# Where the layer-2 weights are split between the feed-forward steps, and the last store in four pieces

**Profile.** How to read it: one execution, slowest core, us unless ns; L and a number is a source line. 1 busy time by engine, 2 the same in 40 slices (tenths; PEclk the granted TensorE clock), 3 DMA queues, 4 the chain that set the end, 5 groups by cost and what they waited for, 6 DMA issues and landing times.

```text
span 1076.5 us, 23216 instructions
## 1 busy us (share of the span) xinstructions
PE 1021.1 (95%) x7521; PEld 1002.6 (93%) x7521; DVE 645.0 (60%) x1661; ACT 504.3 (47%) x1220; POOL 581.9 (54%) x597
## 2 busy tenths in 40 slices
PE   3759999999999999999999998999999999999998
PEld 2649999989999989999999998999999999999998
DVE  6857757746676576677477447555554454454554
ACT  6855657545566355575465225333333323232322
POOL 4977767647866576776578347432323323232322
PEclk9999999999999999999999999999999999999999
DMA  7742243322342232332222514010101010101000
GB/s 204 210 144 73 63 112 92 83 65 69 77 118 72 66 91 61 92 100 74 88 70 57 208 60 142 1 45 1 44 0 44 0 44 0 44 0 44 0 22 22
DMA packets 38751, 75.45 MB, mean 70 GB/s; under 512 B 5824, under 2 KB 23168, under 8 KB 38656
## 3 DMA queue, kind: packets, MB, share of 16 engines
q1 hardware_dynamic: 38656, 74.27, 23.9%
HBM read 59.95 MB, written 14.16 MB: 69 GB/s over the span
## 4 chain that ended last, share of the span: by engine, by line
PE 84%; POOL 6%; issue 4%; DVE 3%; ACT 2%; DMA 0%; SPq 0%; ACTq 0%; DVEq 0%; POOLq 0%
PE ps_u L573 37%; PE ps_u L559 33%; PE ps_t L524 5%; PE ps_o L540 4%; PE ps_s L511 3%; POOL prob L894 2%; PE ps_s L513 2%; POOL g_lo L909 1%; ACT prob L637 1%; POOL w_lo L920 1%; POOL k_ex L879 1%; POOL prob L892 0%; DVE g_tmp L778 0%; DMA w_stage<-w 0%; DVE g_tmp L793 0%
## 5 line engine op out<-in xcount | busy, mean ns | idle before, releaser
L909 POOL TENSOR_TENSOR g_lo<-g_tmp,g_hi 128x288 fp32r<-128x288 f32 x256 | 209.8, 826 | 334.9 <-ACT g_hi L661 334.9
L559 PE MATMUL ps_u<-x_hi,w_hi 128*128 128x288 f32 x1024 | 307.9, 301 | 12.3 <-POOL w_lo L920 5.8
L573 PE MATMUL ps_u<-g_hi,w_hi 128*128 128x288 f32 x1024 | 307.6, 300 | 2.3 <-POOL g_lo L909 2.3
L573 PE MATMUL ps_u<-g_hi,w_lo 128*128 128x288 f32 x1024 | 303.6, 296 | 0.0
L559 PE MATMUL ps_u<-x_lo,w_hi 128*128 128x288 f32 x1024 | 302.8, 296 | 0.0
L559 PE MATMUL ps_u<-x_hi,w_lo 128*128 128x288 f32 x1024 | 302.4, 295 | 0.0
L573 PE MATMUL ps_u<-g_lo,w_hi 128*128 128x288 f32 x1024 | 299.9, 293 | 0.0
L559 PEld LDWEIGHTS ps_u<-x_hi,w_hi 128*128 128x128 f32 x1024 | 193.3, 189 | 14.7 <-issue 9.7
L573 PEld LDWEIGHTS ps_u<-g_hi,w_hi 128*128 128x128 f32 x1024 | 193.4, 189 | 3.3 <-POOL g_lo L909 2.5
L573 PEld LDWEIGHTS ps_u<-g_lo,w_hi 128*128 128x128 f32 x1024 | 195.4, 191 | 0.3
L559 PEld LDWEIGHTS ps_u<-x_lo,w_hi 128*128 128x128 f32 x1024 | 193.6, 189 | 0.9
(11 more groups left out here) (59 smaller groups left out, 1539.2 us busy)
## 6 DMA issues: line engine op xcount, KB each, us to landing
qk_raw<-qk SPq DMA_DIRECT2D x128, 192.0 KB, 3.4
w_stage<-w SPq DMA_DIRECT2D x32, 512.0 KB, 4.4
v_raw<-v SPq DMA_DIRECT2D x32, 160.0 KB, 3.0
y_scratch<-y_sum SPq DMA_DIRECT2D x8, 576.0 KB, 3.3
y<-y_sum SPq DMA_DIRECT2D x8, 576.0 KB, 2.9
x_raw<-x_scratch SPq DMA_DIRECT2D x8, 432.0 KB, 3.5
x_raw<-y_scratch SPq DMA_DIRECT2D x8, 432.0 KB, 3.5
v_raw<-v SPq DMA_DIRECT2D x32, 96.0 KB, 3.2
```

What stands on the lines that cost most here:

```text
L559: last = nc.tensor.matmul(ps_u[:, u % 2, 0:BLK], w[:, fc, P * k:P * k + P], x[:, k, :], start=(k == 0 and x is x_hi and w is w_hi), stop=( ...
L573: last = nc.tensor.matmul(ps_u[:, u % 2, 0:BLK], w[:, fc, DM + P * m:DM + P * m + P], x[:, c, :], start=(c == 0 and w is w_hi and x is g_h ...
L909: nc.gpsimd.tensor_tensor(g_lo[:, fc % HALF, :], g_tmp[:, fc % RING, :], g_hi[:, fc % HALF, :].bitcast(F32), ALU.subtract).then_inc(s_glo, 1)
```

**Old kernel.**

| what | before |
|---|---|
| median of 3 runs (lowest to highest) | 1077.66 us (1077.49 to 1078.03) |
| the profiled execution: its time, its span | 1078.35 us, 1076.5 us |
| TensorE (PE) matmuls busy | 1021.1 us, 95% |
| VectorE (DVE) busy | 645.0 us, 60% |
| ScalarE (ACT) busy | 504.3 us, 47% |
| GpSimd (POOL) busy | 581.9 us, 54% |
| last store, 576 KB, issue to landing, median of 8 | 2.9 us |

**Task.**

```python
# q, k, v: (4, 8, 576, 64); x after attention: (2304, 512)
attn = softmax(causal(q @ k.T / 8 + decay(f)))
x = (attn @ v)                       # heads joined: 2304 x 512
h = x @ w_in                         # layer 1: 512 -> 2048
x = (max(h, 0) + alpha * min(h, 0)) @ w_out
h = x @ w2_in                        # layer 2: 512 -> 2048
g = where(h >= 1, h, where(h <= -1, 0, (h + 1)**2 / 4))
y = g @ w2_out                       # float32
```

**Modification.** The chunks of layer 2 stand at other steps. In the list of a half block's 15 steps, `REFILL` took every second one (hidden 0, 2, 4, 6, output 0, 2, 4, 6). Now chunks 0 to 7 go with hidden 5, 6, 7 and output 0 to 4 of block 8, and chunks 8 to 15 with hidden 7 and output 0 to 6 of block 9. A high part is made by ScalarE ahead of its step's own work, a low part by VectorE or GpSimd after it. The store of the last block is issued per output unit.

```diff
-REFILL = [[step for step in block_steps() if step[1] == half][::2] for half in range(2)]
+REFILL = [[step for step in block_steps() if step[1] == half][first:first + HALF] for half, first in enumerate((HALF - 1, HALF - 3))]
...
             chunk = FC + HALF + REFILL[0].index(before)
         steps.append((step, chunk))
         before = step
-    return steps + [(None, FC + HALF - 1)] if T == NBLK else steps
+    return steps
...
-            store_y(out, 2 * NBLK, NBLK - 1)
-            sp.wait_ge(s_stored, 16 * (2 * NBLK))
+            for m in range(KC):
+                sp.wait_ge(s_ufree, UNITS * (2 * NBLK) + UNITS - KC + m + 1)
+                sp.dma_start(out[NBLK - 1, :, m, :], y_sum[:, m, :]).then_inc(s_stored, 16)
+            sp.wait_ge(s_stored, 16 * (2 * NBLK + KC - 1))
```

**Outcome.** Run time stayed within half a per cent, down by 0.23%.

| | before | after |
|---|---|---|
| median of 20 runs (lowest to highest) | 1076.69 us (1075.75 to 1078.74) | 1074.70 us (1072.26 to 1077.10) |
| ratio, with its 95% interval | | 0.9977 (0.9970 to 0.9985) |
| profiled execution: time, span | 1078.35, 1076.5 us | 1076.09, 1074.3 us |
| PE, DVE, ACT, POOL busy | 1021.1, 645.0, 504.3, 581.9 us | 1020.1, 645.2, 505.0, 587.0 us |
| second half of block 8, from its start to the start of block 9 | 26.42 us | 29.37 us |

A forecast was written before the change was run, and what follows sets the result against it. TensorE was taken to bound the kernel. Of 7.9 us removable by moving the splits, about 7.0 return as other waits; 1077.66 less the remaining 0.9 and 0.5 for the store gives 1076.3 us, range 1073.2 to 1078.6.

The forecast's parts named there:

- the last store: End of the kernel: stored as four pieces, only a quarter is left at the end, about 0.5 us less, an estimate.
- the 7 us that come back: Blocks 8 and 9: of 7.9 us that moving the split can bring, about 7.0 return as other waits; 0.9 stays.
- smaller waits inside block 8's second half: Block 8's second half: about 1 us of smaller waits, on top of the wait for x_lo.
- wait for x_lo of block 9: End of block 8: x_lo comes at about 660.9, against 657.2 for TensorE, 3.7 us of waiting.
- lower clock after that wait: After the longer waits: TensorE's granted clock, 0.93 around the earlier stalls, falls too; no separate size given.
- the unlikely case: Both places: longer waits, GpSimd reaching x_lo after 663 us, and a clock fall give about 1080 us; slower had chance 0.13.
- waits beside block 9's output matmuls: Block 9: VectorE's chunk 10, ahead of the first output unit's copy, waits for GpSimd and holds TensorE about 2.3 us.
- who waits for whom in block 8: Block 8: GpSimd makes three low parts, not two, 2.4 us each, yielding to VectorE two or three times, 1.2 us each.

**Why the prediction was right, and where its terms were off.**

**Outcome.** The forecast was a gain of 1.4 us, with 0.63 of the chance on a change of less than 0.2% or a loss; measured were 2.4 us by the ratio (1.6 to 3.2), 0.23%, and 2.0 us between the medians. The time, 1074.7 us, lies 1.6 us under the forecast 1076.3. About 1.0 us of that is the starting point: three runs of the kernel before gave 1077.66 us, twenty gave 1076.69. The other 0.6 us is gain beyond the forecast, about what the last store brought in the trace above the 0.5 us forecast for it. The waiting engine and the input it waits for in block 8 were foreseen; that the total came out is in part luck, as the terms below show.

**The main cause.** Moving the weight splits beside the output matmuls removes TensorE's waits in block 9 and makes a new one at the end of block 8, which with the slower matmuls after it costs nearly as much. TensorE needs 51.0 us for its matmuls (two halves of 12.79 us hidden and 12.73 us output) between the start of block 8's second half and the start of block 9's second half. It took 58.98 us before and 58.18 after: 7.9 us too many, then 7.1. Block 9's split moved alone took that stretch to 52.45 us and the kernel 5.3 us below before; block 8's moved alone took it to 62.10 us and the kernel 4.5 us above. What block 8's move costs comes of x_lo of block 9, the low part of its input, for which TensorE waits before it starts the block: GpSimd then has three weight low parts before it instead of two, 9.06 us against 4.77, TensorE waits 3.0 us, and its matmuls after the wait take 2.8 us longer at the lower clock. With x_lo put ahead of two of those low parts, and nothing else altered, the stretch was 52.36 us and the kernel 5.6 us below before.

**How the 7 us that come back divide**, forecast and then measured:

| term | forecast | measured |
|---|---|---|
| smaller waits inside block 8's second half | about 1 | 0.9 (656.59 - 630.22 - 25.5) |
| wait for x_lo of block 9 | 3.7 | 3.0 |
| lower clock after that wait | only in the unlikely case | 2.8 (15.60 - 12.79) |
| waits beside block 9's output matmuls | about 2.3 | 0.5 (13.21 - 12.73) |
| sum | 7.0 | 7.1 (58.18 - 51.04; the rounded terms give 7.2) |

The sum was right by luck: 2.8 us that it left out stood against 0.7 and 1.8 us that it had too much.

**Right: who waits for whom in block 8.** The forecast was that subtractions on VectorE and GpSimd shut each other out, and that this, with the third low part, pushes x_lo back. With three of VectorE's subtractions cut from 1024 to 8 columns, GpSimd's own unchanged work before x_lo shrank by 2.9 us, the wait for x_lo from 3.0 to 0.7 us, and the time to 7.4 us below before. The Trainium skill, page "SBUF — State Buffer", section "SBUF: two separate sides", says of the port pair that the two engines share: "The shared pair is an exclusive lock, not a bandwidth split". This case agrees: in that kernel an 8-column subtraction on VectorE took 2.17 us and ended with GpSimd's 1024-column one.

**Mis-sized: block 9.** The forecast had VectorE's low part of chunk 10 queue behind GpSimd's, hold up the copy of the first output unit and TensorE for 2.3 us. VectorE's timeline after:

```profile
680.11 1.24 DVE L819 TENSOR_TENSOR w_lo<-w_stage,w_hi 128x1024 fp32r<-128x1024 f32 x1 [1.27 <-ACT w_hi L676]
681.27 1.00 DVE L803 COPY y_sum<-ps_u 128x288 f32<-128x288 f32 x2
```

and GpSimd's:

```profile
677.62 2.65 POOL L911 TENSOR_TENSOR g_lo<-g_tmp,g_hi 128x288 fp32r<-128x288 f32 x2 [0.90 <-ACT g_hi L663]
680.23 12.45 POOL L922 TENSOR_TENSOR w_lo<-w_stage,w_hi 128x1024 fp32r<-128x1024 f32 x4
```

GpSimd's last g_lo had itself been held up by chunk 8's low part on VectorE and ended at 680.27. VectorE's chunk 10, whose high part was ready just then (in brackets: 1.27 us idle until ScalarE's w_hi), stood there at 680.11, came next, took its short 1.24 us, and GpSimd waited. The order of two instructions 0.1 us apart was guessed the wrong way round, for 1.8 us (2.3 against 0.5). This is read from the trace; no run forced the other order.

**Left out of the sum: the clock.** The prediction named a fall of TensorE's clock only for the slower outcome, with x_lo later than 663 us. But x_lo came at 659.5, and after the 3.0 us wait 24 matmuls ran at a granted clock of 0.50, 1.2 GHz; block 9's first 96 hidden matmuls took 15.60 us instead of 12.79. With the wait gone (x_lo put ahead) or cut to 0.7 us (VectorE's subtractions shortened) the clock stayed at 1.00. The kernel before had already paid such a price: from 680.30 to 684.00, right behind its second wait, its granted clock was 0.55. The Trainium skill, page "TensorE: Matmul & The Clock Gate", section "What's actually happening", has two levels for this clock and nothing between; the windows of 0.50 and 1.00 agree.

**Undersized: the store.** Four pieces were forecast to end the kernel 0.5 us sooner. The tail from the last sum to the end is 3.69 us with one piece and 2.66 with four; it was 2.60 to 2.66 in the four traces with four pieces and 3.65 to 3.74 in the four with one. So about 1.0 us in the trace; a piece landed 1.7 us after its issue, the whole 2.8. Timed alone, the store's change gave a ratio of 1.0000 (0.9991 to 1.0009), which does not show that microsecond and has it at its edge. The trace's 0.8 + 1.0 = 1.8 us lies inside the whole change's 1.6 to 3.2. How much of the measured gain is the store's is settled no better than that: both splits with the store in one piece changed the time by -0.5 us (-1.6 to +0.5), which makes it unlikely that they alone are the whole.

**What to carry to other kernels.**

Moving side work to a slack stretch is paid for at the end of that stretch, by whatever stands behind it in the same engine's program: find the next instruction there that the bottleneck waits for, and put it ahead. Count VectorE's and GpSimd's two-input work from SBUF as one queue, with the longer instruction setting what the shorter one waits. A wait of TensorE of about 3 us is to be priced with slower matmuls after it: 2.8 us here. A later wait takes these up only if what it waits for doesn't itself start from the slowed matmuls. And removing a wait can save more than the wait, if slower matmuls stood behind it.

**What the runs showed of the hardware that was not expected.**

- Turns, one instruction each: with both engines' subtractions queued, GpSimd's low part took 3.38 us (about 2.4 alone) and VectorE's up to 3.40 us (1.2 alone), one of each at a time. A VectorE subtraction of 8 columns took 2.17 us.
- The granted clock fell to 0.50 for 5.7 us after a wait of 3.0 us, and did not fall after one of 0.7 us. In the kernel before it stayed at 1.00 after a wait of 2.8 us (671.0 to 680.3) and was 0.55 for 3.7 us right after a further wait of 2.3 us. With block 8's split moved alone it was 0.50 for 3.0 us after the 3.0 us wait, and after a wait of 2.8 us it stayed at 1.00 for 1.1 us and then was 0.54 for 3.7 us.
- In that last kernel block 9's first half took 32.69 us, against 32.56 before, though it had two stretches at the lower clock instead of one: the first cost 1.6 us, the second was taken up by the wait for g_lo behind it (0.7 us instead of 2.3), and the 57 matmuls after that wait took 7.84 us at full clock, where before they took 9.29.
- A 144 KB store landed in 1.7 us (median of four), the 576 KB one in 2.8.
